# Four filter taps of one channel block: GpSimd products and sums in place of VectorE multiply-adds

## The edit

The four `tapv` steps of tap set 0 (last channel block, tokens 0 to 383, batch 0) leave VectorE's schedule. GpSimd forms each of them in two steps: a product of the shifted row with the tap's weight into `rows_turned`, which nothing else uses in batch 0 at that time, and a sum of that into `gate`. Each step waits for the one before it. They stand in GpSimd's program ahead of its first transfers, and the sigmoid of that set waits for GpSimd's semaphore.

```diff
-        3: [("wd", 0, 0, 0), ("tapj", 0, 3, 0), ("wdl", 0, 0, 0), ("tapv", 0, 0, 1), ("xlo", 0, 0, 0), ("tapv", 0, 0, 2)],
-        4: [("wd", 0, 1, 0), ("tapj", 0, 4, 0), ("wdl", 0, 1, 0), ("tapv", 0, 0, 3), ("wlo", 0, 0, 0), ("tapv", 0, 0, 4)]
+        3: [("wd", 0, 0, 0), ("tapj", 0, 3, 0), ("wdl", 0, 0, 0), ("xlo", 0, 0, 0)],
+        4: [("wd", 0, 1, 0), ("tapj", 0, 4, 0), ("wdl", 0, 1, 0), ("wlo", 0, 0, 0)]
...
+        s_tapp = sem("first_batch_taps_added_by_gpsimd")
...
+            m, first, end = TAP_SETS[0]
+            pool.wait_ge(s_tapa, 1)
+            pool.wait_ge(s_wconv, 16)
+            for t in range(1, TAPS):
+                if t > 1:
+                    pool.wait_ge(s_tapp, 2 * t - 2)
+                pool.tensor_scalar(rows_turned[:, :], xT[:, m, first + t:end + t], wconv[:, m, t:t + 1], None,
+                                   ALU.mult).then_inc(s_tapp, 1)
+                pool.wait_ge(s_tapp, 2 * t - 1)
+                pool.tensor_tensor(gate[:, m, first:end], gate[:, m, first:end], rows_turned[:, :], ALU.add).then_inc(s_tapp, 1)
             pool.wait_ge(s_xc, NCH - 1)
...
-                    act.wait_ge(s_tapv, TAPV_AT["tapv", 0, last_set, TAPS - 1] + 1)
+                    if last_set == 0:
+                        act.wait_ge(s_tapp, 2 * (TAPS - 1))
+                    else:
+                        act.wait_ge(s_tapv, TAPV_AT["tapv", 0, last_set, TAPS - 1] + 1)
```

## The computation

```python
state = alpha[:, :, t, :, None] * state + np.einsum('bhd,bhe->bhde', k[:, :, t], v[:, :, t])
y[:, :, t] = np.einsum('bhd,bhde->bhe', q[:, :, t], state)          # for each of 768 tokens, 8 heads of 48
...
xp = np.concatenate([np.zeros((B, K - 1, D), dtype=np.float32), x], axis=1)      # K = 5
for k in range(K):
    gate_pre += conv_w[k][None, None, :] * xp[:, k:k + S, :]
gate = 1.0 / (1.0 + np.exp(-gate_pre))
val = x @ w_val
return (gate * val @ w_out).astype(np.float32)
...
X = np.fft.fft(x, axis=1)
X = np.fft.fft(X, axis=2)
mixed = np.real(X).astype(np.float32)
u = x + mixed
un = (u - mu) / np.sqrt(var + 1e-06)          # mean and variance over the channels
ch = np.maximum(un @ w_ch1, 0.0) @ w_ch2
return (u + ch).astype(np.float32)
```

## Where the time went without the edit

| what | us |
|---|---|
| median of 3 runs | 538.78 (538.56 to 538.9) |
| the profiled execution | 538.52 |
| its span | 536.7 |
| PE (TensorE matmul) busy | 529.1 |
| DVE (VectorE) busy | 407.0 |
| ACT (ScalarE) busy | 225.9 |
| POOL (GpSimd) busy | 64.3 |

### Its profile

How to read it: one execution, slowest core, us unless ns; L and a number is a source line. 1 busy time by engine, 2 the same in 40 slices (tenths; PEclk the granted TensorE clock), 3 DMA queues, 4 the chain that set the end, 5 groups by cost and what they waited for, 6 DMA issues and landing times.

```text
span 536.7 us, 14404 instructions
## 1 busy us (share of the span) xinstructions
PE 529.1 (99%) x5907; PEld 510.5 (95%) x5907; DVE 407.0 (76%) x902; ACT 225.9 (42%) x535; POOL 64.3 (12%) x127
## 2 busy tenths in 40 slices
PE   7999999999999999999999999999999999999997
PEld 6988999899999999999999999999999999999997
DVE  8998899989858688999977488899966474643322
ACT  5655464434354135445563135444653134322221
POOL 1010000000232001333221002233000000000000
PEclk9999999999999999999999999999999999999999
DMA  8778202354212103465523003275320000011200
GB/s 267 244 269 300 71 18 67 114 160 127 84 64 76 40 1 84 105 159 144 147 81 73 31 2 84 82 180 135 83 67 0 31 2 0 16 45 45 60 15 31
DMA packets 59057, 48.32 MB, mean 90 GB/s; under 512 B 36560, under 2 KB 50000, under 8 KB 58736
## 3 DMA queue, kind: packets, MB, share of 16 engines
q1 hardware_dynamic: 52224, 32.16, 21.1%
q0 software_dynamic: 6336, 14.97, 9.1%
q10 hardware_dynamic: 432, 0.27, 0.2%
HBM read 35.84 MB, written 11.53 MB: 88 GB/s over the span
## 4 chain that ended last, share of the span: by engine, by line
PE 90%; DVE 6%; issue 1%; DMA 1%; ACT 1%; DVEq 0%; SPq 0%
PE bank L1281 45%; PE bank L1424 27%; PE bank L1494 2%; PE bank L1384 2%; PE bank L1457 2%; PE evens L1327 2%; PE bank L1409 2%; DVE w_lo L1204 1%; PE evens L1352 1%; PE bank L1404 1%; PE bank L1528 1%; PE bank L1463 1%; PE evens L1317 1%; DMA a_in<-in_alpha_dram 1%; PE bank L1364 1%
## 5 line engine op out<-in xcount | busy, mean ns | idle before, releaser
L1281 PE MATMUL bank<-unT_hi,w_hi 128*128 128x256 f32 x432 | 122.9, 284 | 0.9 <-DVE h_lo L1263 0.7
L1281 PE MATMUL bank<-unT_lo,w_hi 128*128 128x256 f32 x432 | 122.1, 283 | 0.0
L1281 PE MATMUL bank<-unT_hi,w_lo 128*128 128x256 f32 x432 | 121.4, 281 | 0.0
L1263 DVE SCALAR_TENSOR_TENSOR h_lo<-bank,h_hi 128x256 fp32r<-128x256 f32 x144 | 60.2, 418 | 76.5 <-ACT h_hi L958 71.7
L958 ACT ACTIVATE h_hi<-bank 128x256 fp32r<-128x256 f32 x144 | 54.7, 380 | 149.5 <-PE bank L1281 149.3
L1424 PE MATMUL bank<-w_hi,h_hi 128*128 128x384 f32 x288 | 98.6, 342 | 0.0
L1424 PE MATMUL bank<-w_lo,h_hi 128*128 128x384 f32 x288 | 97.6, 339 | 0.0
L1424 PE MATMUL bank<-w_hi,h_lo 128*128 128x384 f32 x288 | 97.2, 338 | 0.0
L1281 PEld LDWEIGHTS bank<-unT_hi,w_hi 128*128 128x128 f32 x432 | 81.2, 188 | 2.5 <-DVE h_lo L1263 1.2
L1281 PEld LDWEIGHTS bank<-unT_hi,w_lo 128*128 128x128 f32 x432 | 81.6, 189 | 0.0
L1281 PEld LDWEIGHTS bank<-unT_lo,w_hi 128*128 128x128 f32 x432 | 81.4, 189 | 0.0
(11 more groups left out here) (211 smaller groups left out, 1059.2 us busy)
## 6 DMA issues: line engine op xcount, KB each, us to landing
w_raw<-in_w_dram SPq DMA_DIRECT2D x2, 2304.0 KB, 10.5
out_dram<-u POOLq DMA_DIRECT2D x18, 192.0 KB, 2.3
turned_blocks<-turned SPq DMA_DIRECT2D x12, 256.0 KB, 2.8
kdT<-turned_blocks SPq DMA_DIRECT2D x48, 64.0 KB, 2.4
v_in<-in_v_dram SPq DMA_DIRECT2D x12, 224.0 KB, 3.1
keyed<-in_v_dram POOLq DMA_DIRECT2D x24, 112.0 KB, 3.0
a_in<-in_alpha_dram POOLq DMA_DIRECT2D x24, 96.9 KB, 2.4
k_in<-in_k_dram POOLq DMA_DIRECT2D x24, 96.0 KB, 2.5
```

The costliest lines, as they stand in the source:

```text
L1263: dve.scalar_tensor_tensor(h_lo[:, f % HBUF, :], ps[:, 0:GW], 0.0, h_hi[:, f % HBUF, :].bitcast(F32), ALU.max, ALU.subtract).then_inc(s_re ...
L1281: last = pe.matmul(ps, l, r, start=(i == 0), stop=(i == len(mms) - 1))
```

## Timing with the edit

About level: a run takes 0.26% more time than it did.

The changed kernel takes 539.72 us (median of 16 runs, 539.5 to 541.24) against 538.47 us before (16 runs): 1.25 us more, ratio 1.0026 with a 95% interval of 1.0018 to 1.0033. It is slower.

A forecast was written before the change was run, and what follows sets the result against it. The prediction took TensorE to set the pace, so VectorE's work counts only where TensorE waits. Nothing gained and a likeliest loss of 0.4 us gave 539.2 us, between 538.3 and 541.6.

The forecast's parts named there:

- within 0.2%: Whole kernel: time within 0.2% of before, chance 0.55, against 0.05 for faster and 0.40 for slower.
- the likeliest loss: TensorE, from GpSimd reading the same memory as VectorE: 0.4 us, between nothing and some 1.8 us.
- Nothing is gained by freeing VectorE: Four taps off VectorE free about 2.4 us of an engine TensorE isn't waiting for; return about 0.
- GpSimd is in time for the sigmoid: Eight steps from 25.95 us may last 16.7 us until the sigmoid at 42.68; estimated 7 to 18 us.
- GpSimd's reading holds up the scan and the products before the scores: GpSimd reads block VectorE's two-input operations; scaled keys end at 29.65 us, scores start at 30.59, room 0.94 us.
- the strongest case: Scan and two products each wait 0.9 us: keys 2.7 us late, TensorE loses 1.8 us, time 540.5 us.
- No other term: The sum held only nothing gained and between nothing and some 1.8 us lost.

## Afterwards

### Why the prediction was nearly right, and what it lacked

The prediction was 539.2 us in a range of 538.3 to 541.6, with "within 0.2%" as the likeliest case. Measured are 539.72 us, 0.26% slower: inside the range, on the slower side of the likeliest case.

That the figure came within 0.5 us is in part luck. The 539.2 us were 0.4 above the first three runs of the kernel before, 538.78; sixteen runs of it gave 538.47, and 0.4 on top of that would have been 538.87, 0.85 short. Of the change of 1.25 us the likeliest loss foresaw a third, and the prediction gave no working for that 0.4.

The main cause of the outcome is that GpSimd's reading steps hold up VectorE, so that the keys of the fifth chunk reach TensorE late. VectorE's scan takes 2.02 us in place of 1.23 and the product behind it 1.00 in place of 0.67 us while GpSimd multiplies and adds; TensorE waits 0.7 us for the keys and loses 0.8 against the trace of before. The times of VectorE's rows add up: the fourth chunk's query product and the low part behind it are drawn out by 0.76 and 0.74 us, the two taps that no longer stand there gave 1.04 us back (from their starts to those of the operations behind them), so the fifth chunk begins 0.46 us late; its scan and product add 0.79 + 0.33 us, which makes 1.58 us. The room between its keys and its scores was 0.89 us, and 0.69 us are left, near the 0.74 us that TensorE waited. With the same steps run beside VectorE's own taps the kernel became 1.62 us slower, and with steps that only fill memory the scan and product kept their 1.23 and 0.67 us.

- *Nothing is gained by freeing VectorE.* Right. With the four taps formed by no engine, and four operations of one column (0.2 us each) in their places on VectorE, the kernel took 538.47 us against 538.29, no measurable difference: some 1.6 us less work on VectorE bought no time, though the fifth chunk's keys were ready 0.9 us earlier. TensorE didn't wait for a tap before the change.
- *GpSimd is in time for the sigmoid.* Right. Its eight steps took 1.0 to 2.1 us each and ended at 38.54 us, the sigmoid started at 42.95. The estimate, 0.9 to 2.3 us for a step by two selects of 0.29 and 0.76 us, held, but its upper end by luck: in the seven other traces the select of 0.76 us took 0.29.
- *GpSimd's reading holds up the scan and the products before the scores.* Right in kind, at another chunk. The prediction named the fourth chunk's keys, with 0.94 us of room. The product ahead of them was drawn out by 0.76 us and they were still in time. GpSimd was still at work when the fifth chunk came, and there two operations were held up together. With GpSimd doing only two of the four taps, so that it was done before that chunk, the kernel took 538.14 us against 538.37: the hold-ups of the fourth chunk cost nothing. The Trainium skill, SBUF — State Buffer, "Who interferes with whom", says that a VectorE instruction with two inputs in SBUF contends with a GpSimd instruction that reads SBUF and not with one that only writes it. The traces agree on both: the product of 0.67 us took 1.43 beside GpSimd's products and sums, and 0.67 beside its fills. The prediction said that no row showed this, but the trace before had a sign of it. GpSimd's select of 0.76 us began 0.02 us behind a VectorE scan with two inputs; in the seven other traces the select began before the scan. That the scan held it up is the likely reading, not a tested one:

```profile
3.05 0.70 DVE L1076 TENSOR_TENSOR_SCAN lam<-a_in,starts 128x258 f32<-128x258 f32 x1
```
```profile
3.07 0.76 POOL L739 TENSOR_SCALAR_AFFINE_SELECT mask<-mask 128x128 f32<-128x128 f32 x1 [1.54 <-DVE xT L1062]
```

- *The size: 0.4 us as the likeliest loss, 1.8 in the strongest case.* This is the term that was mis-sized: the late keys cost TensorE about 0.8 us, twice the likeliest loss and under half of the strongest case. The strongest case held up the scan and both products of one chunk by 0.9 us each. In the runs a scan or product was drawn out by 0.33 to 0.79 us, spread over two chunks, and the key products not at all.
- *No other term.* This one was missing. About 0.5 us comes from two late steps of VectorE far behind the change, some 0.15 us at 82 us and some 0.35 at 188 us. They are in the changed kernel, in that with the taps left out (538.91 against 538.37) and in that with fills on GpSimd (539.01 against 538.37), and not where VectorE keeps two or all of its taps. Four operations of one column put where the taps stood removed them: the changed kernel then took 539.16 us, 0.87 above the kernel before in place of 1.25, and its wait for keys stayed at 0.8 us. The times with and without these four operations differ by little more than the noise; that the steps come and go, and their 0.5 us, is read from the traces. So they come with VectorE's program being four instructions shorter, not with GpSimd's work and not with VectorE's being early: with the four short operations on VectorE and no steps on GpSimd, the fifth chunk's keys were 0.9 us early and no step was late. What in the shorter program makes these two places late isn't settled.

The sum, from the traces: 0.8 us for the keys and 0.45 to 0.5 for the late steps, which makes 1.25 to 1.3 us; measured are 1.25, with an interval of about 1.0 to 1.8.

### What to carry to other kernels

Before work goes from VectorE to GpSimd, look at which engine waits: if TensorE never waits for that work, nothing can be gained, and a GpSimd step that reads can draw out a VectorE operation with two inputs in SBUF, here by 0.3 to 0.8 us for steps of 1.0 to 2.1 us. Count the room at every consumer for as long as GpSimd will be at work, not only at the first: here the fourth chunk absorbed a hold-up of 0.76 us and the fifth, late by 1.58 us, had room for 0.89. Where differences of 0.1% matter, compare the kernel with one in which the instructions taken out are replaced by very short ones, since taking four of them out moved this kernel by about 0.5 us, apart from their work.

### What the runs showed of the hardware that was not expected

- GpSimd's 128x384 product of one input took 1.25 us the first time and 2.08 the second, the first sum 1.88 us and the last 1.26. VectorE did the product and the sum of a tap in one operation of 0.59 us. The steps cost VectorE more than they saved: two query products, a low part and a scan were drawn out by 0.76, 0.33, 0.74 and 0.79 us, and a sum of the state behind them (0.77 us in place of 0.36) by 0.41, 3.0 us in all, against 2.4 us of taps.
- Not every VectorE operation with two inputs was drawn out: the fourth chunk's key product kept its 0.68 us and the scan at 30.45 us its 1.23 while GpSimd multiplied and added; there GpSimd's steps were the longer ones, a product of 2.08 us and a sum of 1.48, where the shortest took 1.25 and 0.99.
- Four of the five drawn-out operations began while a GpSimd sum ran, and lost 0.41 to 0.79 us; the one that began beside a product lost 0.33. The first query product, the low part and the scan ended 0.56, 0.42 and 1.09 us behind the sum that they had begun beside, a little under their own lengths of 0.67, 0.55 and 1.23, as if each had stood until that sum was done. Sums and products weren't run apart.
- GpSimd's fills, 8.87 us in one stretch, left VectorE's operations untouched.
- Four instructions fewer on VectorE in the first 40 us made steps at 82 and at 188 us start 0.15 to 0.35 us later. At the second place the trace of the changed kernel has one packet of an instruction queue at 189.7 us, 0.7 us behind the late step, and the trace of before has it at 186.4 us, 1.9 us ahead of the same step. The first place has one too, and all eight traces agree: in the three with late steps the packet comes 0.5 to 0.7 us behind the step at both places, in the five others 0.5 to 2.0 us ahead of it. So the two go together, but no run moved the packet by itself, and which makes the other late is open.
